# The order of GpSimd's jobs in the attention stage of a fused kernel: low half of V behind the first normalised output

**Profiler page.** How to read it: one execution, slowest core, us unless ns; L and a number is a source line. 1 busy time by engine, 2 the same in 40 slices (tenths; PEclk the granted TensorE clock), 3 DMA queues, 4 the chain that set the end, 5 groups by cost and what they waited for, 6 DMA issues and landing times.

```text
span 790.8 us, 11231 instructions
## 1 busy us (share of the span) xinstructions
PE 763.3 (97%) x3680; PEld 624.4 (79%) x3680; DVE 458.7 (58%) x809; ACT 369.1 (47%) x686; POOL 238.9 (30%) x150
## 2 busy tenths in 40 slices
PE   3999999999989899999999999999999999999998
PEld 2788888788878688888888888888887888888886
DVE  4899999999979711376665566655584201210220
ACT  2889998898889932443223132331352111211211
POOL 3347655674565744652022020220211000000000
PEclk9999999999999999999999999999999999999999
DMA  5343344334522232241011010110010010001001
GB/s 151 80 118 77 94 98 98 75 93 96 125 86 64 66 114 82 80 158 53 1 54 34 20 53 0 53 28 26 11 44 0 1 40 14 1 15 39 0 0 53
DMA packets 17680, 45.37 MB, mean 57 GB/s; under 512 B 4946, under 2 KB 6994, under 8 KB 17650
## 3 DMA queue, kind: packets, MB, share of 16 engines
q1 hardware_dynamic: 17650, 44.99, 20.7%
HBM read 37.75 MB, written 3.19 MB: 52 GB/s over the span
## 4 chain that ended last, share of the span: by engine, by line
PE 82%; DVE 7%; ACT 4%; issue 4%; DMA 2%; SPq 0%; POOL 0%; DVEq 0%; ACTq 0%
PE psum L986 55%; PE psum L1073 8%; PE psum L940 6%; PE psum L927 5%; PE psum L916 3%; DVE top L745 3%; PE psum L910 2%; ACT prob L524 2%; ACT pt_hi L540 1%; DVE pt_lo L759 1%; DVE x_lo L863 1%; PE psum L901 1%; DMA stage<-in_w_out 1%; PE psum L898 1%; DVE qm L738 1%
## 5 line engine op out<-in xcount | busy, mean ns | idle before, releaser
L759 DVE TENSOR_TENSOR pt_lo<-psum,pt_hi 128x384 fp32r<-128x384 f32 x192 | 97.8, 549 | 11.8 <-ACT pt_hi L540 10.2
L524 ACT ACTIVATE prob<-psum,exp_at 128x768 f32<-128x768 f32 x96 | 96.3, 1003 | 11.6 <-DVE exp_at L752 11.3
L745 DVE TENSOR_REDUCE top<-psum 128x1 f32<-128x768 f32 x96 | 90.9, 946 | 4.3 <-PE psum L916 4.1
L540 ACT ACTIVATE pt_hi<-psum 128x384 fp32r<-128x384 f32 x192 | 84.2, 493 | 19.1 <-PE psum L927 17.7
L632 ACT ACTIVATE relu<-psum 128x512 f32<-128x512 f32 x48 | 28.5, 596 | 137.0 <-PE psum L986 137.0
L986 PE MATMUL psum<-x_hi,w_b 128*128 128x512 f32 (+1 forms) x288 | 90.6, 396 | 0.0
L986 PE MATMUL psum<-x_hi,w_c 128*128 128x512 f32 (+1 forms) x288 | 90.6, 396 | 0.0
L927 PE MATMUL psum<-ident,prob 128*128 128x128 f32 x576 | 83.5, 280 | 4.2 <-DVE pt_lo L759 3.9
L886 DVE TENSOR_TENSOR ab<-psum,a_sb 128x512 f32<-128x512 f32 x24 | 16.6, 691 | 121.3 <-ACT a_sb L682 121.3
L840 DVE SCALAR_TENSOR_TENSOR relu<-psum,relu 128x512 f32<-128x512 f32 x48 | 33.1, 689 | 88.0 <-ACT relu L632 82.9
L403 POOL TENSOR_TENSOR w_b<-stage,w_b 128x1024 fp32r<-128x1024 f32 x18 | 43.6, 2425 | 125.0 <-ACT w_b L551 124.2
(11 more groups left out here) (91 smaller groups left out, 1459.7 us busy)
## 6 DMA issues: line engine op xcount, KB each, us to landing
raw<-in_qk SPq DMA_DIRECT2D x30, 384.0 KB, 5.2
stage<-in_w_out SPq DMA_DIRECT2D x12, 512.0 KB, 3.3
stage<-in_w3t SPq DMA_DIRECT2D x8, 512.0 KB, 3.9
stage<-in_w_in SPq DMA_DIRECT2D x8, 512.0 KB, 3.3
stage<-in_w SPq DMA_DIRECT2D x8, 512.0 KB, 3.2
raw_v<-in_v SPq DMA_DIRECT2D x16, 192.0 KB, 2.8
qm<-both_hi SPq DMA_DIRECT2D x16, 192.0 KB, 2.7
r_sb<-r_rows SPq DMA_DIRECT2D x16, 192.0 KB, 5.4
```

The lines of the kernel that those rows point to most:

```text
L524: act.activation(prob[:, t % 3], score[t % 2], ACT.Exp, bias=exp_at[:, t % 2, 1:2], scale=exp_at[:, t % 2, 0:1], accum_out=rsum[:, (t // 6 ...
L540: act.activation(pt_hi[:, u % 2, 3 * part:3 * part + 3, (t % 3) * P:(t % 3 + 1) * P], turned[part].rearrange("p (j q) -> p j q", j=3), ACT ...
L745: dve.tensor_reduce(top[:, t % 2, 1:2], score[t % 2], AX.X, ALU.max, negate=True).then_inc(top_done, 1)
L759: dve.tensor_tensor(pt_lo[at], turned[part].rearrange("p (j q) -> p j q", j=3), pt_hi[at].bitcast(F32), ALU.subtract).then_inc(pt_lo_done, 1)
```

**Old kernel.**

| | before |
|---|---|
| median of 3 runs | 792.76 us (792.57 to 793.29) |
| the profiled execution | 792.57 us, its span 790.8 us |
| granted clock, mean | 0.998 |
| PE busy | 763.3 us (97%) |
| DVE, ACT, POOL busy | 458.7, 369.1, 238.9 us |
| first `x_of` of the first, second head of a pair | starts at 91.45, 107.00 us |
| first `x_of` one pair later | starts at 123.00 us |
| `k_lo` of the head before | starts at 82.50 us, takes 1.82 us |
| load of Q and K issued behind it | 84.39 us |
| `r_sb` issued behind that | 85.62 us |

**Computes.**

```python
# q, k, v: (2, 8, 768, 64) f32; proj: (64, 6)
q_bucket, k_bucket = 6 sign bits of q @ proj and of k @ proj, as a number
mask = q_bucket[:, :, :, None] == k_bucket[:, :, None, :]
scores = np.where(mask, scale * q @ k.T, -1e9)
attn = softmax(scores)
x = (attn @ v), heads side by side            # (1536, 512)
r = np.maximum(x @ moe_w_in, 0.0)             # 512 -> 2048
x = (s * r * r + b) @ moe_w_out               # 2048 -> 512
out = ((x @ w1) * (x @ w2) @ w3) @ w_out      # 512 -> 1024 -> 1024 -> 512
```

**Change tried.** The jobs of POOL within a pair are put in another order. `v_lo` of the first head goes from in front of `x_of` (unit 2) to behind `scale_q`; `v_lo` of the second head goes from in front of `x_of` (unit 0) to behind it. In the last two pairs `w_out2_low(0)` goes behind `scale_q`, `w_out2_low(2)` in front of `x_of` (unit 3), and `w_low(W3, ...)` in front of `x_of` (unit 1). No job is added or taken away, and the other engines' programs stay as they are.

```diff
             def pair(pr, first=False, last=False, before_last=False):
 
                 if not first:
-                    v_lo(2 * pr, 0)
-                    pool.wait_ge(v_lo_done, 2 * pr + 1)
                     x_of(4 * pr - 2, 2, pr - 1)
                     pool.wait_ge(x_done, 4 * pr - 1)
-                if before_last:
-                    w_out2_low(0)
                 if not last:
                     scale_q(pr + 1, 1)
                     pool.wait_ge(q_scaled, 2 * pr + 4)
                 if not first:
+                    v_lo(2 * pr, 0)
+                    pool.wait_ge(v_lo_done, 2 * pr + 1)
+                    if before_last:
+                        w_out2_low(0)
+                    if last:
+                        w_out2_low(2)
                     x_of(4 * pr - 1, 3, pr - 1)
                     pool.wait_ge(x_done, 4 * pr)
                 if last:
-                    w_out2_low(2)
                     w_out2_low(3)
                 if not last:
                     q_lo(2 * pr + 2, 0)
...
                     x_low(pr - 1)
                     pool.wait_ge(x_lo_done, pr)
+                x_of(4 * pr, 0, pr)
+                pool.wait_ge(x_done, 4 * pr + 1)
                 v_lo(2 * pr + 1, 1)
                 pool.wait_ge(v_lo_done, 2 * pr + 2)
-                x_of(4 * pr, 0, pr)
-                pool.wait_ge(x_done, 4 * pr + 1)
                 if before_last:
                     w_out2_low(1)
+                if last:
+                    w_low(W3, high(w_b, 0), low(w_b, 0), 0)
+                    pool.wait_ge(w_lo_done, W3 + 1)
                 if not (last or before_last):
                     scale_q(pr + 2, 0)
                     pool.wait_ge(q_scaled, 2 * pr + 5)
                 x_of(4 * pr + 1, 1, pr)
                 pool.wait_ge(x_done, 4 * pr + 2)
-                if last:
-                    w_low(W3, high(w_b, 0), low(w_b, 0), 0)
-                    pool.wait_ge(w_lo_done, W3 + 1)
```

**After the run.** The edit cost 1.2% of the run time.

| | before | after |
|---|---|---|
| median of 4 runs | 792.81 us (792.57 to 793.29) | 802.41 us (800.14 to 803.3) |
| ratio after : before | | 1.0118, 95% interval 1.0102 to 1.0135 |
| the profiled execution | 792.57 us, span 790.8 us | 801.51 us, span 799.7 us |
| granted clock, mean, profiled execution | 0.998 | 0.996 |
| first `x_of` of pairs 2 to 6 starts at | 91.45, 123.00, 154.51, 186.01, 217.47 us | 94.88, 127.95, 160.60, 193.74, 226.80 us |

The changed kernel is 9.6 us slower. The MLP stages take what they took: from the last `x_low` (282.05 us before, 291.08 after) to the end it is 508.8 us before and 508.6 after. These and the following times are those of the profiled executions. The growth lies between the first `x_of` of pair 1 (60.29 us before, 61.31 after) and that of pair 6, 157.2 us before and 165.5 after, which is 8.3 of the 8.9 us by which the spans differ.

A forecast was written before the change was run, and what follows sets the result against it. The closed path of GpSimd jobs and sums transfer was to bound attention at 16.4 us per head against PE's 15.75; eleven heads at 0.65 less 0.5 us reserve lose 6.7 us, giving 799.4 us, range 795.5 to 802.5.

The forecast's parts named there:

- That x_of couldn't start earlier: Attention, GpSimd: row sums sent at 85.62 us land 5.4 us later, at 91.0, while v_lo ends at 91.2.
- That the path closes on itself: Next sums queue behind the Q and K load, which waits for k_lo: 16.4 us per head against 15.75, 0.65 lost.
- the ring: GpSimd jobs from x_of to k_lo's end, 9.45 us with v_lo, plus about 7.0 us to the next x_of.
- the 1.3 of the prediction: Attention, per pair of heads: a loss of 1.2 to 1.3 us, from 0.65 us per head.
- That PE's wait for v_lo is the same loss seen from another side, "not on top of it": First head of a pair: PE waits 1.1 us for v_lo at its V product, no loss beyond 1.2 to 1.3 per pair.
- 0.4 us of the wait ahead of `k_lo`: GpSimd, x_of to k_lo's end: 0.4 us of the 8.6 us is slack, so 9.45 us with v_lo inside.
- That all matmuls keep their speed: PE in attention: 31.5 us per pair for twelve query tiles; the sum has no term for slower matmuls.
- The count of heads and the reserve: Attention: about eleven heads bound, 11 x 0.65 less 0.5 us of reserve, is 6.7 us lost.
- about zero there, as priced: Last two pairs, which load weights instead of Q and K and have air: w_low moves priced at zero.

**Why the prediction was right about the mechanism, and short on the size.**

**The cause.** The changed order is slower because the inverse row sums land so late that `x_of` (the multiplication by them), behind which `v_lo` (the low half of V) was put, can't start earlier than before. With the DMA queue changed as well, so that the sums are fetched ahead of the load of Q and K, the changed order took 793.3 us, a ratio of 0.9995 (0.9982 to 1.0008) to the kernel before; without that it takes 802.4 us, 1.0118. The same edit to the old order gave 0.999 (0.9979 to 1.0001), so it repairs and doesn't bring a gain that hides a loss.

**That x_of couldn't start earlier: right.** The prediction set the issue of the sums (85.62 us) and the 5.4 us that they take to land against the end of `v_lo` (91.20 us). In the kernel before, POOL waited 3.1 us in all for the sums and 50.8 us for V's high half; after, it waited 61.3 us for the sums. An idle line of 50.8 us on an engine looked like room, and it was the shadow of a transfer in which `v_lo` ran for free.

**That the path closes on itself: right, and it is about half of the loss.** From the landing of the sums over POOL's jobs to the end of `k_lo` (the low half of K), over the load that waits for `k_lo`, back to the next sums, the prediction added up 16.4 us per head, 32.8 per pair. The four pairs from pair 2 on took 33.0 us each against 31.5. With `v_lo` of the first head placed 1.6 us earlier, in front of `scale_q` (the scaling of Q), the ring has the same jobs while PE's waits for `v_lo` fell from 7.6 to 2.3 us: 5.1 us of loss stayed (ratio 1.0064, 1.0043 to 1.0084), the pairs took 32.4 us, and PE waited for `k_lo` instead. So the ring alone costs at most 0.9 us per pair, less than the 1.3 of the prediction.

**That PE's wait for v_lo is the same loss seen from another side, "not on top of it": wrong. This is the step that failed.** It took 0.4 us of the wait ahead of `k_lo` as slack that the later jobs would use up, and so reckoned 9.45 us from `x_of` to the end of `k_lo`. In pair 3 that stretch took 9.89 us: PE stood idle for 1.57 us until `v_lo` was done, ACT then waited 1.41 us for PE and wrote the high half of K late, and `k_lo` waited 0.71 us for it. With `v_lo` in front of `scale_q`, and the V product 0.50 us late in place of 1.57, ACT waited 0.32 us and `k_lo` 0.16 us. So PE's wait lengthens the ring. With only the first head's `v_lo` moved, where POOL's ring alone, without waits for ACT, would be 31.55 us per pair and nothing be lost, the pairs took 32.3 us and the kernel 802.1 us (1.0101, 1.0084 to 1.0118). The loss sits in that first head: the second head's move alone gave 1.0008 (0.9996 to 1.002). Removing most of the wait for V was worth about 4 us (ratio 1.0064 in place of 1.0118, of 793 us). In the two traces it is 4.3 us: 2.4 us in pairs 2 to 5, all at a granted clock of 1.00, and 1.9 us ahead of pair 2, where the changed kernel has a slow stretch that the other lacks.

**That all matmuls keep their speed: left out of the sum.** PE is granted 2.4 GHz nearly throughout. But in pair 1 of the changed kernel, PE stood idle for 1.76 us up to 65.39 us, waiting for `v_lo`, and 1.5 us later its clock fell. Stretches of 1 us of the kernel after, with the busy time of PE, PEld, DVE, ACT and POOL, then the granted clock, DMA share and GB/s:

```profile
66.00:67.00 1.00, 1.00 (x10) 0.96 (x9) 0.00 (x0) 0.28 (x1) 0.82 (x2) 0.93 0.61 132
67.00:68.00 1.00, 1.00 (x5) 0.81 (x4) 0.76 (x2) 1.00 (x3) 1.00 (x1) 0.50 0.83 240
68.00:69.00 1.00, 1.00 (x5) 1.00 (x4) 0.91 (x2) 1.00 (x3) 0.65 (x1) 0.50 0.06 22
69.00:70.00 1.00, 1.00 (x5) 0.90 (x5) 0.67 (x4) 0.30 (x1) 0.62 (x1) 0.50 0.00 0
70.00:71.00 1.00, 1.00 (x8) 0.96 (x7) 0.20 (x1) 0.72 (x2) 1.00 (x1) 0.86 0.08 3
71.00:72.00 1.00, 1.00 (x7) 0.93 (x7) 1.00 (x3) 1.00 (x3) 0.19 (x1) 1.00 0.00 0
```

The kernel before has no such stretch there, but it has one in pair 6, after PE had stood idle for 2.13 us up to 220.62 us:

```profile
222.00:223.00 1.00, 0.36 (x3) 0.05 (x2) 0.94 (x3) 1.00 (x3) 0.92 (x2) 0.69 0.00 0
223.00:224.00 1.00, 1.00 (x3) 1.00 (x4) 1.00 (x3) 1.00 (x3) 0.92 (x2) 0.50 0.00 0
224.00:225.00 1.00, 1.00 (x5) 0.90 (x5) 0.88 (x2) 0.44 (x1) 0.95 (x1) 0.50 0.00 0
225.00:226.00 1.00, 1.00 (x7) 0.95 (x6) 0.18 (x1) 0.55 (x2) 0.97 (x1) 0.60 0.38 86
```

The changed kernel has one in pair 6 too, from 230.85 us on, so between the two traces the difference is the one in pair 1.

There the clock is at 0.50, that is 1.2 GHz, for some 3.4 us, with PE busy all the time, and the V product's matmuls take 0.52 us instead of 0.34. Half of 3.4 us, an estimate, is 1.7 us lost. The distance from this pair to the next was 33.6 us where the later ones took 33.0 on average. The mean clock of the changed kernel's runs was 0.991 to 0.996, 0.994 on average, that of 19 runs of the kernel before 0.996 to 1.0, 0.997 on average. An estimate from these: 0.003 of 800 us is 2.4 us of the 9.6. The Trainium skill, page "TensorE: Matmul & The Clock Gate", section "What's actually happening", says that the array's clock is throttled by default and that activity releases it; the rows fit that so far as the falls come behind an idle stretch, though idle stretches as long stayed without one (last section).

**The count of heads and the reserve: close.** The prediction took eleven heads at 0.65 us and subtracted 0.5 us of reserve, 6.7 us. Between the traces pair 0 gave 1.0 us, pairs 1 to 5 gave 8.3 us, and the last two pairs with their moved `w_low` jobs (low halves of weights) gave 0.3 us back: about zero there, as priced. Set against the forecast, the 8.9 us are 0.7 us more in pairs 2 to 5 (5.9 for 5.2), 1.1 us more in pair 1 (2.4 for 1.3), where the slow stretch sits, 0.4 us more in pair 0, 0.5 us of reserve that wasn't seen, and 0.4 us less from pair 6 to the end (all rounded). The median, over more runs, grew by 9.6 us. That the total per pair came so near, 33.0 us for 32.8, is in part luck: the ring was priced too high, at 1.3 us for at most 0.9, and the V wait on top at nothing. The median of 802.4 us lay 0.1 us inside the upper end of the range, and two of its four runs, 803.09 and 803.3 us, lay beyond it.

**What stays open.** Behind the first head's move, the second head's move makes the pairs longer (33.0 us, against 32.4 with it put back) though alone it costs nothing; in microseconds of the whole kernel the two intervals overlap (1.0118, 1.0102 to 1.0135, against 1.0096, 1.0067 to 1.0124). The moves of the `w_low` jobs weren't run on top of the old order. On top of the first head's move they can be read: without them the kernel gave 1.0101 (1.0084 to 1.0118), with them 1.0096 (1.0067 to 1.0124), which is no measurable difference. Whether a wait of PE sets off a slow stretch was seen in the order of events only; no run tested it.

**What to carry to other kernels.**

Before a job is moved behind another on an in-order engine, ask what the other one waits for: if that is a transfer which lands just as the first job ends, the first job was free and can cost its length once it stands behind. Here that was seen in the first head of a pair, where PE stood idle for 1.2 to 1.8 us until the job was done; in the second head, moved alone, it cost nothing measurable. Then follow that transfer back; if its issue waits for a job that stands behind it on the same engine, the jobs between form a ring whose length can set the pace, and moving the transfer ahead in its queue can open it: here that took the whole loss away, and brought nothing where the ring didn't bind. Two waits on the way to the same engine need not be one loss counted twice: look at whether the later one delays somebody who feeds the ring.

**What the runs showed of the hardware.**

In the changed kernel an idle stretch of 1.76 us on PE was followed, 1.5 us after its end, by some 3.4 us at 1.2 GHz while PE was busy. In the kernel before the same came after 2.13 us of idleness. But waits of 1.57 us (up to 132.00 us) and 1.79 us (up to 197.79 us) in the changed kernel were not followed by one: in the window from 123 to 216 us the granted clock is 1.00. Nor was a wait of 1.45 us in pair 1 (up to 64.82 us) in the kernel with the second head's `v_lo` put back. The same kernel can get such stretches in one run and not in another: that last one took 796.55 us at a mean clock of 0.999, and 802.0 and 802.47 us at 0.994. So a stall of PE of 1 to 2 us may cost more than its length and widen the spread of the times. That the stall is what brings the clock down fits these rows, and is not shown by them.

The transfer of the inverse row sums, 192 KB, landed 5.4 us after its issue where it stood behind a load of Q and K (two transfers of 384 KB), and 3.3 us after it where it was issued ahead of that load (medians over the 16 transfers of a kernel).
